# Order of the transfer queue and of the pair work in a fused attention and two-network kernel

**Trace summary.** How to read it: one execution, slowest core, us unless ns; L and a number is a source line. 1 busy time by engine, 2 the same in 40 slices (tenths; PEclk the granted TensorE clock), 3 DMA queues, 4 the chain that set the end, 5 groups by cost and what they waited for, 6 DMA issues and landing times.

```text
span 864.8 us, 10770 instructions
## 1 busy us (share of the span) xinstructions
PE 788.7 (91%) x3744; PEld 663.8 (77%) x3744; DVE 357.9 (41%) x524; ACT 436.8 (51%) x795; POOL 394.9 (46%) x359
## 2 busy tenths in 40 slices
PE   3899687687969877999999999999999999999997
PEld 3788686686868855888888888888888888888886
DVE  2778575665858733222422242223222322232222
ACT  2677475575757734344544454445444444444443
POOL 3235262636445349444444444444444444444442
PEclk9899798988989998899999999999999999999999
DMA  6564746545474513333333333333333433343321
GB/s 170 124 168 105 176 109 153 115 123 132 105 175 107 143 47 116 86 96 98 98 97 98 98 89 96 91 95 95 97 98 98 147 97 94 91 121 114 93 86 49
DMA packets 50485, 94.86 MB, mean 110 GB/s; under 512 B 11136, under 2 KB 13184, under 8 KB 50432
## 3 DMA queue, kind: packets, MB, share of 16 engines
q1 hardware_dynamic: 50432, 94.18, 40.6%
HBM read 66.06 MB, written 3.24 MB: 80 GB/s over the span
## 4 chain that ended last, share of the span: by engine, by line
PE 69%; issue 12%; POOL 8%; SPq 4%; DVE 3%; DMA 2%; ACT 2%; ACTq 0%; POOLq 0%; DVEq 0%
PE ring L750 31%; PE ring L774 8%; PE ring L772 7%; PE trans L772 7%; PE trans L774 7%; PE out_acc L733 3%; POOL even L336 2%; DMA y_qk<-lo 2%; POOL lo L302 2%; POOL rest L341 1%; PE ring L702 1%; PE trans L714 1%; DVE neg_max L578 1%; PE ring L703 1%; PE out_acc L689 1%
## 5 line engine op out<-in xcount | busy, mean ns | idle before, releaser
L366 POOL TENSOR_TENSOR wo_lo<-w_raw,wo_hi 128x512 fp32r<-128x512 f32 x96 | 124.1, 1293 | 283.7 <-ACT wo_hi L497 283.7
L750 PE MATMUL ring<-x_hi,wi_hi 128*128 128x512 f32 x384 | 153.3, 399 | 6.3 <-POOL wi_lo L361 6.3
L750 PE MATMUL ring<-x_lo,wi_hi 128*128 128x512 f32 x384 | 152.9, 398 | 0.0
L750 PE MATMUL ring<-x_hi,wi_lo 128*128 128x512 f32 x384 | 152.8, 398 | 0.0
L504 ACT ACTIVATE act_raw<-ring 128x512 f32<-128x512 f32 x96 | 57.4, 598 | 149.9 <-PE ring L750 149.9
L578 DVE TENSOR_REDUCE neg_max<-ring 128x1 f32<-128x768 f32 x96 | 91.4, 952 | 91.4 <-PE ring L703 91.1
L361 POOL TENSOR_TENSOR wi_lo<-w_raw,wi_hi 128x512 fp32r<-128x512 f32 x96 | 124.5, 1297 | 4.5 <-ACT wi_hi L491 4.5
L456 ACT ACTIVATE probs<-ring,neg_max 128x768 f32<-128x768 f32 x96 | 86.7, 903 | 73.7 <-DVE neg_max L578 72.5
L733 PE MATMUL out_acc<-pt_hi,v_two 128*128 128x390 f32 x192 | 74.9, 390 | 41.2 <-ACT odd L479 34.7
L639 DVE SCALAR_TENSOR_TENSOR act_raw<-act_raw,s_col 128x512 f32<-128x512 f32 x48 | 38.7, 807 | 149.2 <-ACT act_raw L504 149.2
L642 DVE SCALAR_TENSOR_TENSOR act_raw<-act_raw,ring 128x512 f32<-128x512 f32 x48 | 33.0, 688 | 161.1 <-ACT act_raw L504 161.1
(11 more groups left out here) (85 smaller groups left out, 1367.6 us busy)
## 6 DMA issues: line engine op xcount, KB each, us to landing
w_raw<-in_w_in SPq DMA_DIRECT2D x96, 256.0 KB, 2.8
w_raw<-in_w_out SPq DMA_DIRECT2D x96, 256.0 KB, 2.6
raw<-in_qk SPq DMA_DIRECT2D x16, 384.0 KB, 4.5
x_qk<-hi SPq DMA_DIRECT2D x32, 192.0 KB, 3.9
y_qk<-hi SPq DMA_DIRECT2D x32, 192.0 KB, 4.5
y_qk<-lo SPq DMA_DIRECT2D x32, 192.0 KB, 5.2
inv_rows<-inv_dram SPq DMA_DIRECT2D x16, 384.0 KB, 4.2
v_raw<-in_v SPq DMA_DIRECT2D x16, 192.0 KB, 4.0
```

The lines of the kernel that those rows point to most:

```text
L366: g.tensor_tensor(wo_lo[u % 2][:], w_raw[:, (2 * u + 1) % RW], words(wo_hi[u % 2][:]), ALU.subtract).then_inc(wo_lo_done, 1)
L750: m = mm(hid[u % 2], a[u % 2][:, w], c[:, x], start=n == 0, stop=n == 3 * KT - 1)
```

**Timings so far.**

- median of 3 runs: 865.97 us (864.78 to 869.26)
- the profiled execution, its own time: 866.7 us
- its span: 864.8 us
- TensorE matmul busy: 788.7 us, 91% of the span
- ScalarE, GpSimd, VectorE busy: 436.8, 394.9, 357.9 us
- granted TensorE clock, mean of the span: 0.963
- TensorE busy, 60 to 345 us: 231.23 of 285 us, clock 0.91
- TensorE busy, 400 to 865 us: 460.44 of 465 us, clock 1.00

**Reference program.**

```python
B, H, S, D = 2, 8, 768, 64
q_bucket = sum over 6 bits of ((q @ proj) > 0) * 2**bit      # k_bucket likewise
scores = where(q_bucket[:, None] == k_bucket[None, :], (q @ k.T) / 8, -1e9)
attn = exp(scores - max); attn /= attn.sum(-1) + 1e-9
x = (attn @ v), heads side by side                            # 1536 x 512, float32
h = x @ w_in;  x = (s * relu(h)**2 + b) @ w_out               # 512 -> 2048 -> 512
h = x @ w_in2; out = (h * clip(h + 3, 0, 6) / 6) @ w_out2     # 512 -> 2048 -> 512
```

**Change tried.** In SyncE's program the store of the inverses and their return become two steps: head h-1 is stored and head h-2 is spread in one iteration. The transfer of the bits moves ahead of `bring_together`. The last heads' transfers are interleaved with the first weight loads. In GpSimd's program the pair work (`normalise`, `mean_of_values`, `add_mean`, `x_low`) starts a step or more later and is spread over more steps, and after the loop over more units; ScalarE's and VectorE's programs follow. TensorE's `first(0)` moves one step earlier, `first(1)` stays at the same step and comes behind the value products of it.

```diff
-            def spread_inverses(h):
+            def store_inverses(h):
                 sp.wait_ge(inv_done, h + 1)
                 sp.dma_start(inv_dram[h]..., inv[:, h]).then_inc(inv_stored, 16)
+
+            def spread_inverses(h):
                 sp.wait_ge(inv_stored, h * 16 + 16)
                 if h >= 2:
                     sp.wait_ge(mean_done, h // 2)
...
                     place(h + 1)
+                if h + 1 < NH:
+                    place_bits(h + 1)
                 if h >= 2:
                     bring_together(h - 2)
-                if h + 1 < NH:
-                    place_bits(h + 1)
+                    spread_inverses(h - 2)
                 if h >= 1:
-                    spread_inverses(h - 1)
+                    store_inverses(h - 1)
...
             bring_together(NH - 2)
+            spread_inverses(NH - 2)
+            store_inverses(NH - 1)
+            for q in range(RW, RW + 4):
+                load_weights(q)
+            bring_together(NH - 1)
             spread_inverses(NH - 1)
-            bring_together(NH - 1)
-            for q in range(RW, 2 * NUNIT):
+            for q in range(RW + 4, 2 * NUNIT):
...
         # GpSimd, in the loop
+                pair = (h - 4) // 2
                 if t == 0 and h % 2 == 0 and h >= 4:
-                    add_mean((h - 4) // 2)
+                    normalise(pair)
+                if t == 1 and h % 2 == 0 and h >= 4:
+                    mean_of_values(pair)
...
                 if t == 2 and h % 2 == 0 and h >= 4:
-                    x_low((h - 4) // 2)
-                if t == 3 and h + 2 < NH:
+                    add_mean(pair)
+                if t == 4 and h + 2 < NH:
                     split_low(h + 2)
-                if t == 3 and h % 2 and h >= 3:
+                if t == 5:
+                    values_low(h)
+                if t == 5 and h % 2 == 0 and h >= 4:
+                    x_low(pair)
+                if t == 5 and h % 2 and h >= 3:
                     add_rest((h - 3) // 2)
-                if t == 4:
-                    values_low(h)
-                if t == 5 and h % 2 and h >= 3:
-                    normalise((h - 3) // 2)
-                    mean_of_values((h - 3) // 2)
...
         # GpSimd behind the loop: wi_low and wo_low of units 1 to 8, and between them
-            add_mean(6), x_low(6) behind unit 1; add_rest(7), normalise(7), mean_of_values(7)
-            around unit 3, add_mean(7), x_low(7) around unit 4
+            normalise(6), mean_of_values(6), add_mean(6) around units 1 and 2, x_low(6) behind 3,
+            add_rest(7) in 4, normalise(7) in 5, mean_of_values(7) and add_mean(7) in 6, x_low(7) behind 8
...
         # ScalarE
-                if t == (2 if h else 4) and h + 2 < NH:
+                if t == (3 if h else 4) and h + 2 < NH:
                     split_high(h + 2)
-                if t == 3 and h < NH:
+                if t == 4:
                     values_high(h)
-                if t == 1 and h % 2 == 0 and 4 <= h <= NH:
+                if t == 4 and h % 2 == 0 and 4 <= h:
                     x_high((h - 4) // 2)
...
         # TensorE
+                if i == NU:
+                    pe.wait_ge(exp_done, NU - 1)
+                    first(0)
                 n = j - VLAG
                 if n >= 0 and n % QT < 4:
                     value_products(n // QT, n % QT)
-                if i == NU + 1:
-                    pe.wait_ge(exp_done, NU)
-                    first(0)
-                if i == NU + LAG:
+                if i == NU + 2:
                     first(1)
+            pe.wait_ge(exp_done, NU)
             pe.wait_ge(pt_lo_done, NH * GROUPS)
             second(0)
```

More of the change, by code:

```diff
@@ L403, in _ @@
                 if t == 2 and h % 2 == 0 and h >= 4:
-                    x_low((h - 4) // 2)
-                if t == 3 and h + 2 < NH:
+                    add_mean(pair)
+                if t == 4 and h + 2 < NH:
                     split_low(h + 2)
-                if t == 3 and h % 2 and h >= 3:
-                    add_rest((h - 3) // 2)
-                if t == 4:
-                    values_low(h)
-                if t == 5 and h % 2 and h >= 3:
-                    normalise((h - 3) // 2)
-                    mean_of_values((h - 3) // 2)
+                if t == 5:
[3 more added lines that the diff above has]
+                if t == 5 and h % 2 and h >= 3:
+                    add_rest((h - 3) // 2)
+                if i == NU - 6:
+                    wi_low(0)
                 if i == NU - 4:
-                    wi_low(0)
-                if i == NU - 2:
                     wo_low(0)
-            add_mean(NH // 2 - 2)
+            pair = NH // 2 - 2
             wi_low(1)
@@ L421, in _ @@
             inverses(NH - 1)
+            normalise(pair)
             wo_low(1)
-            x_low(NH // 2 - 2)
+            mean_of_values(pair)
             wi_low(2)
+            add_mean(pair)
             wo_low(2)
             wi_low(3)
-            add_rest(NH // 2 - 1)
-            normalise(NH // 2 - 1)
-            mean_of_values(NH // 2 - 1)
             wo_low(3)
-            add_mean(NH // 2 - 1)
+            x_low(pair)
             wi_low(4)
+            add_rest(pair + 1)
             wo_low(4)
-            x_low(NH // 2 - 1)
-            for u in range(5, NUNIT):
+            wi_low(5)
+            normalise(pair + 1)
+            wo_low(5)
+            wi_low(6)
+            mean_of_values(pair + 1)
+            add_mean(pair + 1)
+            wo_low(6)
+            wi_low(7)
+            wo_low(7)
+            wi_low(8)
+            wo_low(8)
+            x_low(pair + 1)
+            for u in range(9, NUNIT):
                 wi_low(u)
@@ L532, in _ @@
             split_high(1)
-            for i in range(NU + QT):
+            for i in range(NU + LAG):
                 h, t = divmod(i, QT)
@@ L538, in _ @@
                     exponential(i)
-                if LAG <= i < NU + LAG:
+                if i >= LAG:
                     for n in groups_of(i - LAG):
                         turned_high(n)
-                if t == (2 if h else 4) and h + 2 < NH:
+                if t == (3 if h else 4) and h + 2 < NH:
                     split_high(h + 2)
-                if t == 3 and h < NH:
+                if t == 4:
                     values_high(h)
-                if t == 1 and h % 2 == 0 and 4 <= h <= NH:
+                if t == 4 and h % 2 == 0 and 4 <= h:
                     x_high((h - 4) // 2)
+                if i == NU - 7:
+                    wi_high(0)
                 if i == NU - 5:
-                    wi_high(0)
-                if i == NU - 3:
                     wo_high(0)
+                if i == NU - 2:
+                    wi_high(1)
             act.wait_ge(sb_loaded, 32)
-            for u in range(NUNIT):
+            hidden(0)
+            read_first_half(NH - 1)
+            wo_high(1)
+            for u in range(1, NUNIT):
                 if u + 1 < NUNIT:
@@ L556, in _ @@
                 hidden(u)
-                if u % NF == 0 and u:
+                if u % NF == 0:
                     read_acc(u // NF - 1)
@@ L561, in _ @@
                 if u == 3:
+                    x_high(NH // 2 - 2)
+                if u == 7:
                     x_high(NH // 2 - 1)
@@ L614, in _ @@
             hash_bits(0, 1)
-            for i in range(NU + QT):
+            for i in range(NU + LAG + 1):
                 h, t = divmod(i, QT)
@@ L626, in _ @@
                     row_max(i)
-                if LAG < i <= NU + LAG:
+                if i > LAG:
                     for n in groups_of(i - LAG - 1):
@@ L672, in _ @@
                 hidden(u)
+                if u == 0:
+                    read_second_half(NH - 1)
                 if u % NF == 0 and u:
```

**Outcome.** New time over old: 0.9364, so faster.

The kernel after takes 812.38 us (median of 4 runs, 810.8 to 813.01), the kernel before 867.62 us beside it (median of 4 runs, 864.78 to 869.38). The ratio is 0.9364, with a 95% interval of 0.933 to 0.9397: 55 us less. The forecast was 822 us, 811 to 838.

What follows compares the result with a forecast made beforehand. The prediction took TensorE to bound the kernel, except in the attention loop, where it stands still once in every two heads. 866 less 37 (loop) less 7 (behind the loop) is 822 us, range 811 to 838.

Steps and rivals of the forecast that it cites:

- Direction: Whole kernel: faster, at a chance of 0.94; within half a per cent 0.03, slower 0.03.
- main mechanism: Attention loop: SyncE's wait for the pair's mean delays transfers out of `hi`, ScalarE's split and TensorE; 34.0 us in five waits.
- The loop's term: Attention loop: removing the stall makes a pair 5.9 to 7 us shorter, five times, with some clock regained; 37 us.
- the 7 us behind the loop: Behind the loop: spreading pair work over more units removes most of TensorE's 6.3 us for `wi_lo` and the slow clock; 7 us.
- lost nine microseconds: SyncE's queue in the loop: everything behind the spread's wait for the pair's mean was held up nine microseconds.
- a later stretch that has no such stall: 231 matmuls in 41.24 us at clock 1.00; at that rate a pair's 183 take 32.7 us, gaining 5.9 us.
- 1 to 2 us a pair more for the clock: Attention loop: denser matmul work may also win back some of the clock, 1 to 2 us a pair.
- The rival: Attention loop: later splits and pair work make a new wait in every head, 4 us more, near 875 us; slower 0.03.

**Why the prediction was right, and 10 us short.**

The forecast was 822 us in a range of 811 to 838 us; measured were 812.38 us, 55 us below the kernel before and 1.4 us above the lower end of the range. Direction and main mechanism were right. The loop's term, 37 us, was too small, and the 7 us behind the loop were expected from waits that did not go.

**The main cause is the wait for a pair's mean in the middle of SyncE's queue.** Before, SyncE stored a head's inverses and then stood for nine microseconds, in every second head, until GpSimd had ended the last pair's mean and so freed the one buffer of spread inverses. The transfers of the next head's high parts stood behind it. ScalarE could not split another head before they had landed, it had the split ahead of emptying `out_acc`, and so TensorE stood, 34.0 us in five waits. Taking that wait away and nothing else, by a second buffer with every order as before, brought the kernel to 824.77 us from 868.0 us. The queue's new order alone brought the same, 823.82 us. So 43 to 44 of the 55 us are what this wait cost. The other thing that the new order takes out of the queue, the wait for the store's landing, did not matter: with the second buffer SyncE still waited 1.2 to 2.1 us for it in every head, and nothing measurable was lost. I had said that everything behind the wait "lost nine microseconds"; that is the length of the wait and not of the loss. With the queue's new order alone SyncE, with no pair's mean in its way, still stood for 3.1 us at this place, until GpSimd had made a head's low part.

**The loop's term, 37 us, was too small.** The prediction took a pair to become some 7 us shorter, five times, from the stalls' length and from the rate of a later stretch that has no such stall: 231 matmuls in 41.24 us, which makes 32.7 us a pair instead of 38.56 us, and 1 to 2 us a pair more for the clock. Measured were 29.3 us a pair: six pairs took 175.9 us instead of 225.3 us, 49.4 us less, of which 40.0 us are TensorE's idle time and 9.4 us its matmul time. With the queue's new order alone they took 184.1 us, 41.2 us less, near the 37 us. Three things stand behind the difference:

- The pace. The stretch that it was taken from was no bound: it has 3.74 us of idle time of its own.
- The clock. Six pairs' matmul time fell from 182.96 to 173.53 us, 9.4 us, with the granted clock going from 0.91 to 1.00. That is 1.6 us a pair, as large as named. But the rate of a stretch at 1.00 against one at 0.91 holds the clock's part already. Read as five times 5.9 us plus 1.5 us for the clock, which makes the 37 us, the sum counts the clock twice and the idle time too low. It belongs to the removed stall: with the queue's order alone the matmul time was already 173.50 us. The idle time of the stall and the slow clock beside it are two separate costs, and both came back. The Trainium skill, "TensorE: Matmul & The Clock Gate", "What's actually happening", says that TensorE runs at 2.4 GHz when busy and at 1.2 GHz after idling; the trace agrees, with 0.91 where TensorE stood 7 us in five of six pairs and 1.00 where it did not.
- ScalarE's order, which the sum left out; together with the later pair work it makes the other 8.2 us of the six pairs (184.1 against 175.9 us). Before, it split the next head (0.84 us) right ahead of emptying `out_acc`, and TensorE waited up to 0.7 us for that in a head even where nothing was late. With the split behind the read those waits vanish. Putting the split back ahead of the read in the kernel after, and the values' split a step earlier with it, cost 10.3 us, 822.71 us against 812.38 us, and brought back 6.8 us of such waits. The Trainium skill, the same page, "Architectural detail: the array is 16× 32×32, not 1× 128×128", calls ScalarE's queue "strict FIFO"; the trace of the kernel before agrees: ScalarE read `out_acc` at 134.22 us, only when the split that stood ahead of it had begun at 133.48 us, after 5.81 us of standing.

**The stall could have been cured from ScalarE's side only in small part.** With the split behind the read and the old queue the kernel took 852.89 us, 15 us less than the 868.0 us before: TensorE then waited 15.1 us for the low part of the same late split and still 13.2 us for `odd`. A late transfer finds the next consumer.

**ScalarE's order and the later pair work on GpSimd pay only together.** The sum priced neither in the loop. With the queue's and ScalarE's new orders but the old pair work the kernel took 831.31 us, slower than with the queue's alone (823.82 us). GpSimd's run of seven operations then ended just where ScalarE wanted `x_hi`, ahead of emptying `out_acc`, and TensorE waited 13.0 us for `odd`. With the later pair work and the new order behind the loop but the split early, the kernel took 822.71 us, 1 us from the queue's order alone. With all of them it takes 812.38 us. So the parts do not add: the queue's order brings 44 us, ScalarE's on top of it costs 7 us, and with the later pair work and `x_hi` behind the read, and the new order behind the loop, 19 us more are gained, 17 of them in the twelve heads. Which of these moves makes it so, the later pair work or the later `x_hi`, was not run apart.

**"Spreading that over more units should remove most of it": it did not.** I put 7 us on the stretch behind the loop, by removing TensorE's waits for `wi_lo`. The stretch from the fifteenth head's read to the networks' fifth first product became 4.0 us shorter, but those waits grew from 6.3 to 8.5 us, in two waits of 4.05 and 4.49 us. So this step of the prediction failed, and that 4 of its 7 us came all the same is luck as far as the reason given goes. The same fault as in the loop is now there. SyncE stood behind the loop in `bring_together`, for a sum of the pair before, and the weights stood behind it:

```profile
267.41 2.31 POOL even L356
269.76 0.03 issue
269.79 0.46 SPq L235
270.25 0.05 issue
270.32 0.03 issue
270.35 0.54 SPq L225
270.89 0.05 issue
270.94 0.58 SPq L219
271.53 0.05 issue
271.58 3.75 DMA w_raw<-in_w_in
```

These are pieces of the chain that ended last, in the kernel after (start, length, what; `issue` is time in which nothing was waited for that the profile shows): GpSimd's sum, three transfers of SyncE, then the weights that the fourth unit needed. From 252 to 270 us no transfer ran at all, as the window shows (range, length, busy time of PE, PEld, DVE, ACT and POOL with instructions, granted clock, DMA share, GB/s):

```profile
252.00:270.00 18.00, 16.91 (x87) 14.45 (x86) 9.57 (x13) 8.90 (x17) 15.23 (x13) 1.00 0.00 0
```

The second wait comes from the order on GpSimd and ScalarE: GpSimd stood for `x_hi`, which ScalarE's program makes only behind the fourth unit's work, and the fifth unit's `wi_lo` stood behind the low part that GpSimd was to make from it (the timeline, idle time in brackets):

```profile
286.09 1.68 POOL L362 TENSOR_TENSOR x_lo<-even,x_hi 128x768 fp32r<-128x768 f32 x1 [5.55 <-ACT x_hi L504]
287.72 1.27 POOL L368 TENSOR_TENSOR wi_lo<-w_raw,wi_hi 128x512 fp32r<-128x512 f32 x1
```

Both readings are from the trace; no run with another order behind the loop was made. What the 4.0 us there consist of was not taken apart either.

**The rival, a new wait in every head, came in a part of the change and not in the whole.** I had it at 4 us more a head, near 875 us. In the kernel after the transfers out of the high parts land in time for the split a step later, and from 60 us on no wait of TensorE's inside the loop is longer than 1.1 us. But the late split with the old pair work did show a new wait, of up to 2.3 us in every second head; it came from GpSimd's run of pair work, which the rival named, and not from the landing of the transfers.

**What to carry to other kernels.**

In a queue that issues in order, a wait costs what stands behind it, not what it guards. Look which of its waits ends last, and move it behind the transfers that others need, or give its buffer a twin; here either brought the same 43 to 44 us. Then look at each engine: what frees a buffer that TensorE wants goes ahead of work that may stand waiting, which was worth 10 us here. Such moves do not add up one by one, since a later split can make another engine's run end at the wrong place, so time them together. When a stall is removed from a dense stretch, count its idle time and the slow clock beside it once each, the clock from the matmul busy times of two stretches; and before taking a pace from another stretch, look how long TensorE stands still in it.

**What the runs showed of the hardware.**

- With TensorE standing 7 us in five of six pairs of heads (38.6 us each) the mean granted clock was 0.91, and the matmul time was 182.96 us against 173.53 us for the same work at 1.00. The clock's share was about a fifth of the loop's gain (9.4 of 49.4 us).
- The small inverses' store to DRAM (128 partitions) let SyncE go on 1.2 to 2.1 us after its issue had ended, with the DMA engines' share at 0.64 in the kernel with the second buffer. In the kernel before, where it follows transfers that were all issued late and together, this took 3.7 to 4.8 us in every second head.
- The DMA engines carried 173 GB/s at a share of 0.76 in the denser loop, against 132 GB/s at 0.54 before. By medians of the whole execution the large transfers landed nearly as fast: those out of `lo` after 5.1 us against 5.2, those out of `hi` after 4.2 and 4.8 us against 3.9 and 4.5. The small store of the inverses landed after 4.2 us against 2.2.
